# Expert weights loaded as two transfers of 512 columns per piece instead of one of 1024

### What does this kernel compute?

```python
x = attention(q, k, v, mem_k, mem_v)            # 3072 tokens x 512
h = x @ w_in                                    # 512 -> 1024
solu = h * softmax(h)
x = layer_norm(solu) * g_ln @ w_out             # 1024 -> 512
logits = x @ w_gate
e_idx = np.argmax(logits, axis=1)
for e in range(8):
    mask = e_idx == e
    h = np.maximum(x[mask] @ w1[e], 0.0)        # w1[e]: 512 x 1024
    ye = h @ w2[e]                              # w2[e]: 1024 x 512
    out[mask] = gate_w[mask, None] * eom[mask, e, None] * ye
```

### Which lines change?

Each piece of 1024 columns is issued as two transfers of 512 columns (`DM` is 512, `CH` 1024) on the same queue, one behind the other. Both add 16 to the semaphore of the piece, and those who wait for the piece wait for 32 per expert instead of 16. The waits around the issue stay as they were.

```diff
                     part, c = divmod(m, n)
                     if not (isinstance(e, int) and e == 1):
                         sp.wait_ge(w_ready[part], (e - 2) * n + (c + 2))
-                    sp.dma_start(raw[part][:, c * CH:(c + 1) * CH], source(m * CH, (m + 1) * CH)).then_inc(raw_s[part][c], 16)
+                    for half in range(2):
+                        at, of = c * CH + half * DM, m * CH + half * DM
+                        sp.dma_start(raw[part][:, at:at + DM], source(of, of + DM)).then_inc(raw_s[part][c], 16)
                     if m:
                         part, c = divmod(m - 1, n)
-                        sp.wait_ge(raw_s[part][c], e * 16)
+                        sp.wait_ge(raw_s[part][c], e * 32)
                         sp.sem_inc(raw_done_s, 1)
...
                     for c in range(W1C // CH):
                         at = part * W1C + c * CH
-                        act.wait_ge(raw_s[part][c], e_next * 16)
+                        act.wait_ge(raw_s[part][c], e_next * 32)
                         nc.scalar.activation(slot[:, at:at + CH], raw[part][:, c * CH:(c + 1) * CH],
                                              ACT.Copy).then_inc(w_hi[part][c], 1)
```

### What does the profiler show before the change?

How to read it: one execution, slowest core, us unless ns; L and a number is a source line. 1 busy time by engine, 2 the same in 40 slices (tenths; PEclk the granted TensorE clock), 3 DMA queues, 4 the chain that set the end, 5 groups by cost and what they waited for, 6 DMA issues and landing times.

```text
span 696.9 us, 16417 instructions
## 1 busy us (share of the span) xinstructions
PE 673.4 (97%) x5100; PEld 578.8 (83%) x5101; DVE 490.5 (70%) x803; ACT 355.1 (51%) x825; POOL 232.4 (33%) x480
## 2 busy tenths in 40 slices
PE   8897999999999999999999979999999999999996
PEld 7677889898989989989988767788888888788885
DVE  5676888888888888887816547555858676767542
ACT  5764666656656666664425417324454444454220
POOL 0222244654411111121220444454444434445341
PEclk9999999999999999999999999999999999999999
DMA  9915887878676677552146588954989797963432
GB/s 305 353 39 168 220 202 210 204 215 216 158 195 147 159 185 169 144 136 78 62 129 192 169 243 210 253 133 99 258 211 276 212 286 198 261 163 106 102 97 56
DMA packets 69450, 125.75 MB, mean 180 GB/s; under 512 B 10718, under 2 KB 43742, under 8 KB 69280
## 3 DMA queue, kind: packets, MB, share of 16 engines
q1 hardware_dynamic: 44160, 84.62, 43.6%
q0 software_dynamic: 9408, 24.07, 11.7%
q10 hardware_dynamic: 15840, 16.52, 10.9%
HBM read 73.78 MB, written 14.09 MB: 126 GB/s over the span
## 4 chain that ended last, share of the span: by engine, by line
PE 81%; DMA 5%; DVE 5%; issue 4%; ACT 3%; ACTq 1%; POOL 0%; DVEq 0%; SPq 0%; POOLq 0%
PE banks L1458 73%; PE banks L1501 4%; PE banks L1476 2%; DMA weights<-w_both 2%; DMA r_quads<-r_sb 1%; DMA x_quads<-xs 1%; ACTq L857 1%; DVE slots_hi_lo L1398 1%; ACT prob L740 1%; DMA u_quads<-u_sb 1%; DVE e_sb L1078 1%; PE banks L1617 1%; DVE hmax L1071 0%; PE banks L1641 0%; ACT prob_start L727 0%
## 5 line engine op out<-in xcount | busy, mean ns | idle before, releaser
L1458 PE MATMUL banks<-slots_hi_lo,rT_hi 128*128 128x512 f32 x464 | 143.3, 390 | 0.3 <-issue 0.3
L1458 PE MATMUL banks<-slots_hi_lo,xsT_hi 128*128 128x512 f32 x464 | 126.1, 394 | 5.6 <-issue 4.1
L1458 PEld LDWEIGHTS banks<-slots_hi_lo,xsT_hi 128*128 128x128 f32 x464 | 87.1, 189 | 26.1 <-issue 8.3
L1458 PEld LDWEIGHTS banks<-slots_hi_lo,rT_hi 128*128 128x128 f32 x464 | 86.8, 188 | 18.9 <-issue 1.1
L1458 PE MATMUL banks<-slots_hi_lo,rT_lo 128*128 128x512 f32 x232 | 90.3, 389 | 0.0
L1458 PE MATMUL banks<-wout_hi,uT_hi 128*128 128x264 f32 x384 | 81.4, 293 | 2.3 <-ACT x L803 2.1
L1458 PE MATMUL banks<-wout_hi,uT_lo 128*128 128x264 f32 x384 | 78.4, 286 | 0.0
L1458 PE MATMUL banks<-wout_lo,uT_hi 128*128 128x264 f32 x384 | 78.3, 286 | 0.0
L654 POOL DMA_DIRECT2D x_quads<-xs x108 | 61.1, 571 | 47.9 <-DMA xs<-x_rows,rows_now 42.6
L1458 PE MATMUL banks<-slots_hi_lo,xsT_lo 128*128 128x512 f32 x232 | 72.2, 393 | 0.0
L1258 DVE TENSOR_TENSOR rT_lo<-banks,rT_hi 128x1024 fp32r<-128x1024 f32 x29 | 35.5, 1224 | 49.2 <-ACT rT_hi L868 47.0
(11 more groups left out here) (182 smaller groups left out, 1236.1 us busy)
## 6 DMA issues: line engine op xcount, KB each, us to landing
raw_w<-experts SPq DMA_DIRECT2D x56, 512.0 KB, 5.1
r_quads<-r_sb ACTq DMA_DIRECT2D x104, 128.0 KB
u_quads<-u_sb SPq DMA_DIRECT2D x88, 128.0 KB, 3.4
v_sb<-v_win SPq DMA_DIRECT2D x24, 384.0 KB, 5.3
k_sb<-k_win SPq DMA_DIRECT2D x22, 384.0 KB, 3.8
prob_quads<-prob SPq DMA_DIRECT2D x63, 128.0 KB, 3.7
x_quads<-xs POOLq DMA_DIRECT2D x108, 64.0 KB
x_rows<-x SPq DMA_DIRECT2D x24, 264.0 KB, 2.1
```

Of the source, the lines that this page charges most:

```text
L1458: ins = mm(o, lhs, rhs(part, k, n), start=(k == first and lhs is not None and part == 0 and parts == (0, 1)), stop=(k == final and parts = ...
```

### How fast was the old version?

| | |
|---|---|
| median of 3 runs | 696.79 us (695.79 to 701.34) |
| the profiled execution's own time | 698.69 us |
| its span | 696.9 us |
| TensorE (PE) busy | 673.4 us, 97% |
| VectorE (DVE) busy | 490.5 us, 70% |
| ScalarE (ACT) busy | 355.1 us, 51% |
| GpSimd (POOL) busy | 232.4 us, 33% |
| raw weight transfers | 56 of 512 KB, 5.1 us from issue to landing |

### What was predicted before the run?

The prediction took TensorE to bound the kernel in the expert stage. To 696.8 us it added 0 to 0.5 us for DMA effects, with SyncE's issues paid from waiting: 697.0 us, range 694.5 to 700.5 us.

### What happened to the run time?

The edit hardly moved the run time (-0.34%).

With the change the kernel took 696.48 us (median of 20 runs, 693.20 to 698.83); the kernel before took 698.03 us beside it (20 runs, 695.79 to 701.70). The ratio is 0.9966, with a 95% interval of 0.9952 to 0.9980. The time lies within the forecast range, but the forecast was the same time or up to 0.5 us more, and the measured change is a gain. One caution: the kernel before, measured against itself, came out at 0.9976 (0.9962 to 0.9991), so groups of runs differ by more than these intervals allow, and the size of the gain is less sure than its interval says. A ratio here is estimated over all runs of the two groups and is not exactly the quotient of their medians.

The account below looks back on a forecast made before the run.

Parts of the forecast that it names:

- SyncE's 56 more issues: Expert stage, SyncE's queue: 56 added issues of about 0.33 us, 18.5 us in all, paid from its waiting.
- no engine came to wait for raw weights: Expert stage: neither ScalarE nor VectorE waits for raw weights, and a piece landing a microsecond later harms nobody.
- the chance of a change below 1%: Whole kernel: the time with the change stays within 1% of the time before, chance 0.91.
- the point, 697.0 us: Whole kernel: the single predicted time, from 696.8 us before plus 0 to 0.5 us.
- both act on the latency of transfers with slack: Expert stage: dearer packets and shorter queues move TensorE's 5.8 us idle by perhaps a few tenths either way.
- 15% more time: Weights' DMA transfers: two packets of 121 ns replace one of 211 ns, 15% more time, 4% of the engines' capacity.
- small transfers would queue behind shorter packets: DMA engines, expert stage: transfers of relu result and token rows queue behind shorter packets, set against the added packet time.
- The rival that the split as such lets others in: Follow-up theory on DMA queues: shorter, separately counted transfers help; three pieces in halves would keep 0.996 to 0.997; no chance given.

### Why was the prediction wrong?

**The main cause.** The weights are loaded in pieces of 512 KB, at most two of them under way, and small transfers that bring token rows to TensorE's tiles share the DMA engines with them. Issuing a piece as two halves, the second some 0.5 us behind the first, left fewer bytes of weights issued and not yet moved: a byte of weights waited 3.1 and 3.2 us from issue to the end of its packet in two traces of the changed kernel, and 3.5 us in both traces of the kernel before, 11% less. GpSimd's wait for gathered token rows fell from 42.6 and 43.9 us to 33.8 and 37.4 us. The kernel took 0.9966 of the time before (0.9952 to 0.9980). That this is the cause rests on kernels to either side. With four transfers per piece a byte waited 2.6 us, GpSimd 26.3 us, and the kernel took 0.9933 of the time before. With halves but three pieces allowed under way, a byte waited 4.05 us, GpSimd 48.0 us, and the kernel took 1.0128. With the weights of experts 2 to 7 left out, GpSimd waited 12.5 us, and the kernel took 0.9928. For the change itself, whose gain is little more than the 0.24% by which the kernel before differed from itself, the cause is inferred from these.

**What held.** The kernel is bound by TensorE in this stage; SyncE's 56 more issues were paid out of its waits; no engine came to wait for raw weights. The range and the chance of a change below 1% held. That the point, 697.0 us, is only 0.5 us from the measured 696.48 us is luck: it stood on a time before of 696.8 us, the median of 3 runs, which became 698.03 us with 20, so a forecast rise of 0.2 us is set against a measured fall of 1.6 us.

**The step that failed: "both act on the latency of transfers with slack".** The forecast weighed shorter queues against dearer packets and called the result 0 to 0.5 us slower, since TensorE waited only 5.8 us in the stage and the small transfers seemed to have time to spare. But those waits end with VectorE or with nothing that is shown, and behind them stands a chain: a gather, the placing of its rows, a transposition, and the splitting. Leaving out the weights of experts 2 to 7 cut TensorE's waits from 5.8 us to 2.5 us and the kernel's time to 0.9928. So more than half of that idle time, and some 5 us of the kernel, hung on transfers that the forecast called slack. It is the price from which the change can take its part. In the traces it has two halves that the forecast did not tell apart: 3.3 us of waiting, and 1.7 us for a fall of the granted clock to 1.2 GHz behind TensorE's pause near 403 us, which was there in both traces of the kernel before and is missing without those weights.

**The term that was mis-sized: "15% more time" for packets of 2 KB.** It came from a line through the packet times of two queues, which move different things. In the stage the weights' queue took 29.8% of the DMA engines' time after the change and 29.0% before, 3% more instead of 15%. Only at 1 KB did a price show: 31.8% against 27.4 and 28.1% in the later stretch, 13 to 16% more, and even that kernel was the fastest of those that load all weights.

**What the forecast did not have: fewer bytes under way.** It said that small transfers would queue behind shorter packets. That is not it: with 2 KB packets in one transfer per piece a byte waited as long as before (3.55 us), GpSimd's wait was 42.9 us and the ratio 1.0011. What counts is that SyncE issues the second half some 0.5 us after the first, and waits for both halves of a piece, while at most two pieces are under way. The rival that the split as such lets others in can't be all of it: with three pieces under way, as many transfers of the same size, the kernel was 1.28% slower. That it adds something is not excluded. Fewer bytes are no gain by themselves either: with whole pieces and one under way a byte waited 2.7 us, but the last expert's weights came late, TensorE waited 5.4 us for them, and the ratio was 1.0022.

**What the Trainium skill says to it.** In "Perfetto Trace Analysis", section "DMA Optimizations", the Trainium skill says that larger transfers use the memory's bandwidth better, and that splitting may let a task finish sooner "If DMA engines are generally idle". The DMA engines here were not: 92% busy from 500 to 540 us before the change, and the split gained. The first rule fits the rows of 1 KB (13 to 16% more engine time), but time was not bound by bandwidth here, and the measurement decides. The section "Queues, rings and completion order" of "DMA: Bandwidth & Descriptors" in the Trainium skill has each DMA engine take turns between queues packet by packet, where a packet typically holds 9 to 17 descriptors. The packets of the profile here are single rows of 4 or 2 KB, so halving them need not have halved a turn; that halving them alone did not shorten the small transfers' waits is what the single transfer of 2 KB rows shows.

**What stays open.** TensorE's waits are no smaller in the two traces of the changed kernel (6.5 and 5.9 us) than in those of the kernel before (5.8 and 6.6 us). From the first load of weights to the end, the two traces of the kernel before took 336.8 and 337.9 us, those of the change 336.9 and 335.9 us, and that of four transfers 334.8 us; most of what the last two save against the first is the fall of the clock near 405 us that they lack (1.7 us). Over whole series the mean granted clock rose from 0.9959 before to 0.9974 in the second series of the change and to 0.9980 with four transfers, by my estimate from 1.7 us for each 0.0024 worth 1.0 of 3.5 us and 1.5 of 4.8 us. So some of the gain goes through the clock and more does not, and where that remainder is gained isn't shown. Nor is it explained why TensorE's pause near 403 us stayed at 2.6 us when only the loads of experts 1 and 2 were in quarters. The kernel before against itself gave 0.9976, so the gain may be as little as 0.1% or as much as 0.4%. Its sign rests on two series of the change and on the kernels with more and with fewer bytes under way.

### What carries over to other kernels?

Bulk transfers that are issued early and have slack of their own are not free: small transfers on which a chain of work hangs wait behind what they have under way (here 42.6 us of GpSimd's waits became 12.5 us without them). Give the prefetch a limit in bytes, tight enough to keep the small ones quick and loose enough to keep its own deadline; here two pieces in halves or quarters did best, three in halves cost 1.3%, and one whole piece starved the last expert. Before explaining a difference of 0.3% from two profiles, find where in the span they part, and compare the falls of the clock: here the first pair parted at 59 us, 300 us ahead of the changed line's first use.

### What was not expected of the hardware?

Packets of 2 KB instead of 4 KB took only 3 to 4% more of the DMA engines' time, and 1 KB 13 to 16% more. The granted TensorE clock fell to 1.2 GHz after a pause of some 2 us in one execution and not in another of the same kernel (around 59 us in the first trace of the kernel before, and not there in the second). Ahead of the last microseconds of the span each fall lasted 3.4 us or twice that, and 3.4 us at the lower clock cost 1.7 us; together with other differences, executions of the kernel before spread over 6 us.
